# Attention and two expert layers on one core: head 1's clusters behind the first scores, row sums from ScalarE's accumulator

## The diff under test

Five things change.

The clusters of head 1 leave the prologue. On DVE `clusters(1)` runs at g = -1 after `maximum(1)`; on PE `logits(1)` after `scores(1)` and `turn_one_hot(1)` in step 0; on ACT `mask_rows_out(1)` in step 0. The first half of `logits(2)` moves from tile 0 to tile 1.

The arithmetic of the centroids: DVE makes the squares and their sum, ACT the root, and ACT the two scaled copies that were L596 and L597. The tables of the root and of the exponential are called up early by an instruction on a small tile each.

Memsets: only those that head 0 needs come first; those of QQ[1] and KK[1] go behind the copies of the turned centroids, and SP waits for them ahead of `move_mask(1)`. SP loads v of head 0 ahead of head 0's moves.

The row sums come from the accumulator output of the exponential. `denom` has a column for it and one set once to 1e-9; `invert(h)` runs in tile 5 of the head itself and waits for the exponentials only. The column of ones leaves v: 192 and 128 columns.

```diff
@@ attention
-        v_cut = [sb(f"v_cut{s}", [P, T, VW], BF16) for s in range(2)]
+        v_cut = [sb(f"v_cut{s}", [P, T, 3 * D], BF16) for s in range(2)]
-        denom = [sb(f"denom{s}", [P, T], F32) for s in range(2)]
+        denom = [sb(f"denom{s}", [P, T, 2], F32) for s in range(2)]
+        total = [sb(f"total{s}", [P, T], F32) for s in range(2)]
@@ sync
             load_qk(1)
+            load_v(0)
             sp.wait_ge(cleared, 2)
             move_hi(0)
             move_lo(0)
             move_mask(0)
-            load_v(0)
             load_qk(2)
             move_hi(1)
             move_lo(1)
+            sp.wait_ge(cleared, 3)
             move_mask(1)
@@ scalar
+                if t == 0 and h >= 2:
+                    act.wait_ge(inverse, 2 * (h - 1))
                 nc.scalar.activation(as_banks(p_exp[g % PX][:, :]), both(s_ps[g % 2]), ACT.Exp,
-                                     bias=neg_max[:, g % PB:g % PB + 1]).then_inc(exp_done, 1)
+                                     bias=neg_max[:, g % PB:g % PB + 1],
+                                     accum_out=denom[h % 2][:, t, 0:1]).then_inc(exp_done, 1)
...
-            act.wait_ge(cent_in, 16)
-            nc.scalar.activation(sq[:, :], cn[:, :], ACT.Square, accum_out=cstat[:, 0:1]).then_inc(cent_sq, 1)
-            act.wait_ge(cent_sq, 1)
-            nc.scalar.activation(cstat[:, 1:2], cstat[:, 0:1], ACT.Sqrt).then_inc(cent_sq, 1)
+            act.wait_ge(cleared, 1)
+            nc.scalar.activation(exp_table[:, 0:1], mask_scale[32:64, 0:1], ACT.Sqrt)
+            act.wait_ge(cent_step, 2)
+            nc.scalar.activation(cstat[:, 1:2], cstat[:, 0:1], ACT.Sqrt).then_inc(cent_root, 1)
+            nc.scalar.activation(exp_table[:, 1:2], mask_scale[32:64, 0:1], ACT.Exp)
             cut_high(0)
-            act.wait_ge(const_in, 16)
-            nc.scalar.activation(exp_table[:, :], ident[:, 0:1], ACT.Exp)
-            act.wait_ge(cleared, 2)
+            act.wait_ge(cent_step, 7)
+            for i in range(2):
+                ins = copy(cn2[:, D * i:D * (i + 1)], cn[:, :], scale=cstat[:, 5:6])
+            ins.then_inc(cent_sq, 1)
             cut_high(1)
             mask_rows_out(0)
-            mask_rows_out(1)
...
+                    if g == 0:
+                        mask_rows_out(1)
@@ vector
             def invert(h):
-                dve.wait_ge(pv_out, T * (h + 1))
+                dve.wait_ge(exp_done, T * (h + 1))
-                V.tensor_reduce(denom[s][:, :], pv_sb[s][:, :, 3 * D:VW + 1], AX.X, ALU.add).then_inc(inverse, 1)
+                V.tensor_reduce(total[s][:, :], denom[s][:, :, :], AX.X, ALU.add).then_inc(inverse, 1)
...
-            for s in range(2):
-                V.memset(QQ[s][64:P, 1, :].bitcast(F32), 0.0)
-                V.memset(KK[s][64:P, 1, :].bitcast(F32), 0.0)
+            V.memset(QQ[0][64:P, 1, :].bitcast(F32), 0.0)
+            V.memset(KK[0][64:P, 1, :].bitcast(F32), 0.0).then_inc(cleared, 1)
...
+            dve.wait_ge(cent_in, 16)
+            chain(V.tensor_tensor(sq[:, :], cn[:, :], cn[:, :], ALU.mult))
+            chain(V.tensor_reduce(cstat[:, 0:1], sq[:, :], AX.X, ALU.add))
             dve.wait_ge(qk_in[0], 32)
...
-            V.tensor_scalar(cn2[:, 0:D], cn[:, :], cstat[:, 5:6], None, ALU.mult)
-            chain(V.tensor_scalar(cn2[:, D:2 * D], cn[:, :], cstat[:, 5:6], None, ALU.mult))
...
+            V.memset(QQ[1][64:P, 1, :].bitcast(F32), 0.0)
+            V.memset(KK[1][64:P, 1, :].bitcast(F32), 0.0).then_inc(cleared, 1)
+            for s in range(2):
+                V.memset(denom[s][:, :, 1:2], 1e-9)
             clusters(0)
-            clusters(1)
             for g, h, t, real in steps():
...
+                if g == -1:
+                    clusters(1)
...
-                    if t == LAG and h >= 1:
-                        invert(h - 1)
+                    if t == T - 1:
+                        invert(h)
             start.top(dve, 0, 0)
-            invert(HEADS - 1)
@@ tensor
-                    mm(pv_ps[:, 0:VW], p_hi[g % PB][:, kt, :], vc[:, kt, :], start=kt == 0, stop=False)
+                    mm(pv_ps[:, 0:3 * D], p_hi[g % PB][:, kt, :], vc[:, kt, :], start=kt == 0, stop=False)
...
-            pe.wait_ge(cent_step, 6)
+            pe.wait_ge(cent_sq, 1)
...
-            logits(1)
-            turn_one_hot(1)
...
+                if g == -1:
+                    logits(1)
                 if real:
                     turn(g, 1)
-                    if t == 0 and h + 2 < HEADS:
+                    if g == 0:
+                        turn_one_hot(1)
+                    elif t == 0 and h + 2 < HEADS:
...
-                        logits(h + 2, TH, T)
+                        logits(h + 2, TH if h else 0, T)
```

More of the change, by code:

```diff
@@ L170, in attention @@
         neg_max = sb("neg_max", [P, PB], F32)
-        denom = [sb(f"denom{s}", [P, T], F32) for s in range(2)]
+        denom = [sb(f"denom{s}", [P, T, 2], F32) for s in range(2)]
+        total = [sb(f"total{s}", [P, T], F32) for s in range(2)]
         recip = [sb(f"recip{s}", [P, T], F32) for s in range(2)]
-        pv_sb = [sb(f"pv_sb{s}", [P, T, VW + 1], F32) for s in range(2)]
+        pv_sb = [sb(f"pv_sb{s}", [P, T, 3 * D], F32) for s in range(2)]
         x_rows = [sb(f"x_rows{s}", [P, T, 2 * D], F32) for s in range(2)]
@@ L185, in attention @@
         sq = sb("sq", [P, D], F32)
-        exp_table = sb("exp_table", [P, 1], F32)
+        exp_table = sb("exp_table", [32, 2], F32)
         g_col = sb("g_col", [P, a["g_ln"].shape[1]], F32)
@@ L208, in attention @@
         mask_moved = [sem(f"mask_moved{s}") for s in range(2)]
+        one_hot_set, cent_root = sem("one_hot_set"), sem("cent_root")
         cleared, cent_step, cent_sq, cent_tr, cent_ready, ident_cut = (
@@ L403, in low_dense @@
                                  ALU.subtract).then_inc(dense_step, 1)
-            Gp.memset(one_hot[:, :, :, :], 0.0).then_inc(cleared, 1)
+            Gp.memset(one_hot[:, :, :, :], 0.0).then_inc(one_hot_set, 1)
             cut_low(0)
@@ L469, in weighted_out @@
                     act.wait_ge(norm_step, NORM * (h - 1))
-                copy(pv_sb[h % 2][:, t, 0:VW], pv_ps[:, 0:VW]).then_inc(pv_out, 1)
+                copy(pv_sb[h % 2][:, t, :], pv_ps[:, 0:3 * D]).then_inc(pv_out, 1)
             def x_out(n, i):
@@ L538, in marks @@
                     dve.wait_ge(oht_full, h)
+                else:
+                    dve.wait_ge(one_hot_set, 1)
                 mine = lg_eq[:, :, :].rearrange("p (t s) c -> p t s c", s=2)
@@ L562, in invert @@
                 s = h % 2
-                dve.wait_ge(pv_out, T * (h + 1))
+                dve.wait_ge(exp_done, T * (h + 1))
                 if h >= 2:
                     dve.wait_ge(norm_step, NORM * (h - 1))
-                V.tensor_reduce(denom[s][:, :], pv_sb[s][:, :, 3 * D:VW + 1], AX.X, ALU.add).then_inc(inverse, 1)
+                V.tensor_reduce(total[s][:, :], denom[s][:, :, :], AX.X, ALU.add).then_inc(inverse, 1)
                 dve.wait_ge(inverse, 2 * h + 1)
-                V.reciprocal(recip[s][:, :], denom[s][:, :]).then_inc(inverse, 1)
-            for s in range(2):
-                V.memset(QQ[s][64:P, 1, :].bitcast(F32), 0.0)
-                V.memset(KK[s][64:P, 1, :].bitcast(F32), 0.0)
+                V.reciprocal(recip[s][:, :], total[s][:, :]).then_inc(inverse, 1)
             V.memset(mask_scale[0:32, :], -FAR)
[L574 to L578, removed]
+            V.memset(mask_scale[32:64, :], 1.0).then_inc(cleared, 1)
+            V.memset(cent_w[:, :, :], 0.0)
+            V.memset(QQ[0][64:P, 1, :].bitcast(F32), 0.0)
+            V.memset(KK[0][64:P, 1, :].bitcast(F32), 0.0).then_inc(cleared, 1)
             step = [0]
@@ L584, in chain @@
                 dve.wait_ge(cent_step, step[0])
+            dve.wait_ge(cent_in, 16)
+            chain(V.tensor_tensor(sq[:, :], cn[:, :], cn[:, :], ALU.mult))
+            chain(V.tensor_reduce(cstat[:, 0:1], sq[:, :], AX.X, ALU.add))
             dve.wait_ge(qk_in[0], 32)
             V.tensor_scalar(qk[0][0:D, :], qk[0][0:D, :], SCALE, None, ALU.mult).then_inc(q_scaled, 1)
-            dve.wait_ge(cent_sq, 2)
+            dve.wait_ge(cent_root, 1)
             chain(V.tensor_scalar(cstat[:, 2:3], cstat[:, 1:2], 1e-30, None, ALU.max))
@@ L595, in _ @@
             chain(V.reciprocal(cstat[:, 5:6], cstat[:, 5:6]))
-            V.tensor_scalar(cn2[:, 0:D], cn[:, :], cstat[:, 5:6], None, ALU.mult)
-            chain(V.tensor_scalar(cn2[:, D:2 * D], cn[:, :], cstat[:, 5:6], None, ALU.mult))
             dve.wait_ge(const_in, 16)
             V.tensor_copy(ident16[:, :], ident).then_inc(ident_cut, 1)
-            dve.wait_ge(cent_tr, 1)
             for i in range(2):
+                dve.wait_ge(cent_tr, 1)
                 V.tensor_copy(cent_w[D * i:D * (i + 1), :, C * i:C * (i + 1)],
                               misc[D * i:D * (i + 1), 0:P].rearrange("p (h c) -> p h c", c=C)).then_inc(cent_ready, 1)
```

(13 more changed lines are left out.)

1 line of the change is left out of this document (removed).

## The computation

```python
# q, k, v: (2, 8, 768, 64); centroids: (8, 16, 64)
c_n = centroids / (norm(centroids) + 1e-6)
q_assign = argmax(q_n @ c_n.T);  k_assign = argmax(k_n @ c_n.T)
scores = where(q_assign[:, None] == k_assign[None, :], scale * q @ k.T, -1e9)
attn = exp(scores - max(scores))
attn = attn / (sum(attn) + 1e-9)
x = attn @ v                    # then rows of 512 = 8 heads of 64
# a dense layer (x @ w_in, h * softmax(h), layer norm, @ w_out),
# then an expert layer that sends each row to one of 8 experts
```

## Baseline

| | |
|---|---|
| median of 3 runs | 717.92 us (714.87 to 720.31) |
| the profiled execution | 717.02 us, span 715.2 us |
| busy: PE, PEld | 636.6 us (89%), 570.7 us (80%) |
| busy: DVE, ACT, POOL | 432.9 us (61%), 397.0 us (56%), 294.8 us (41%) |
| attention | from the start to about 300 us |
| instructions | 12775 |

### One profiled run, no edit

How to read it: one execution, slowest core, us unless ns; L and a number is a source line. 1 busy time by engine, 2 the same in 40 slices (tenths; PEclk the granted TensorE clock), 3 DMA queues, 4 the chain that set the end, 5 groups by cost and what they waited for, 6 DMA issues and landing times. The chain is left out here.

```text
span 715.2 us, 12775 instructions
## 1 busy us (share of the span) xinstructions
PE 636.6 (89%) x4596; PEld 570.7 (80%) x4596; DVE 432.9 (61%) x788; ACT 397.0 (56%) x671; POOL 294.8 (41%) x277
## 2 busy tenths in 40 slices
PE   2799999999999999789999998726998999999993
PEld 1799989898989899578888887615897988888982
DVE  6588888888888887356646546162563326545620
ACT  3488888887878788345454454202454335444520
POOL 3447676767876857357321000012123030341221
PEclk9999999999999999989999999956999999999997
DMA  5746565545464430073110000008666255666310
GB/s 124 214 113 155 129 159 127 141 113 150 123 163 120 111 90 2 0 245 139 45 47 26 15 30 16 29 20 292 208 210 197 83 182 192 233 206 209 110 35 12
DMA packets 37379, 86.10 MB, mean 120 GB/s; under 512 B 6719, under 2 KB 8895, under 8 KB 37314
## 3 DMA queue, kind: packets, MB, share of 16 engines
q1 hardware_dynamic: 33474, 75.78, 36.0%
q0 software_dynamic: 3840, 9.45, 3.9%
HBM read 53.74 MB, written 12.58 MB: 93 GB/s over the span
## 5 line engine op out<-in xcount | busy, mean ns | idle before, releaser
L557 DVE TENSOR_TENSOR p_lo<-lnt_ps,p_hi 128x384 f16<-128x384 f32 x192 | 104.6, 547 | 29.4 <-ACT p_hi L433 29.3
L433 ACT ACTIVATE p_hi<-lnt_ps 128x384 f16<-128x384 f32 x192 | 91.6, 489 | 50.7 <-PE lnt_ps L675 48.0
L552 DVE TENSOR_REDUCE neg_max<-h_ps 128x1 f32<-128x768 f32 x96 | 91.4, 952 | 20.7 <-PE h_ps L664 20.5
L675 PE MATMUL lnt_ps<-consts,p_exp 128*128 128x128 f32 x576 | 93.1, 277 | 7.6 <-DVE p_lo L557 5.7
L687 PE MATMUL one_ps<-v_cut,p_hi 128*128 128x193 bf16 x576 | 92.0, 248 | 0.7 <-ACT pv_sb L433 0.7
L664 PE MATMUL h_ps<-KK,QQ 128*128 128x384 f32 x384 | 91.9, 362 | 0.0
L1260 POOL DMA_INDIRECT out<-x_t,info x24 | 24.3, 1013 | 160.5 <-ACT x_t L1269 124.8
L688 PE MATMUL one_ps<-v_cut,p_lo 128*128 128x129 bf16 x576 | 89.5, 219 | 0.0
L455 ACT ACTIVATE p_exp<-h_ps,neg_max 128x768 f32<-128x768 f32 x96 | 86.4, 900 | 1.7 <-DVE neg_max L552 1.7
L675 PEld LDWEIGHTS lnt_ps<-consts,p_exp 128*128 128x128 f32 x576 | 69.7, 144 | 19.0 <-issue 12.7
L664 PEld LDWEIGHTS h_ps<-KK,QQ 128*128 128x128 f32 x384 | 63.4, 192 | 0.2 <-issue 0.2
(11 more groups left out here) (225 smaller groups left out, 1676.7 us busy)
## 6 DMA issues: line engine op xcount, KB each, us to landing
w_raw<-in_w SPq DMA_DIRECT2D x40, 512.0 KB, 5.1
x_t<-in_w SPq DMA_DIRECT2D x24, 512.0 KB
QQ<-qk_hi SPq DMA_DIRECT2D x32, 192.0 KB, 3.2
KK<-qk_hi SPq DMA_DIRECT2D x32, 192.0 KB, 3.7
qk<-in_qT SPq DMA_DIRECT2D x16, 192.0 KB, 3.7
qk<-in_kT SPq DMA_DIRECT2D x16, 192.0 KB, 4.4
QQ<-qk_lo SPq DMA_DIRECT2D x16, 192.0 KB, 4.0
KK<-qk_lo SPq DMA_DIRECT2D x16, 192.0 KB, 4.1
```

Of the source, the lines that this page charges most:

```text
L433: return nc.scalar.activation(out, in_, ACT.Copy, **kw)
L552: V.tensor_reduce(neg_max[:, g % PB:g % PB + 1], both(s_ps[g % 2]), AX.XY, ALU.max, negate=True).then_inc(max_done, 1)
L557: V.tensor_tensor(p_lo[g % PB][:, TH * i:TH * (i + 1), :], t_ps[i][:, 0:HALF].rearrange("p (k q) -> p k q", q=P), p_hi[g % PB][:, TH * i:T ...
L675: ins = nc.tensor.transpose(t_ps[i][:, P * k:P * (k + 1)], p_exp[g % PX][:, P * kt:P * (kt + 1)], ident)
```

## A guess before measuring

TensorE, busy 97.02 of 100 us in the steady loop, was taken to set the pace. Terms -3.1 - 6.0 + 0.3 - 0.4 - 0.6 = -9.8 took 717.0 to 707.2, with 0.9 for the median 708.1, said as 708; range 703 to 718.

## On the chip

Change in run time: -1.6%.

| | before | after |
|---|---|---|
| median | 718.7 us (714.87 to 720.31, 4 runs) | 707.59 us (705.71 to 708.04, 4 runs) |
| ratio | | 0.984 [0.9813, 0.9867] |
| profiled execution, span | 717.02, 715.2 | 708.04, 706.3 |
| first scores, first low half | 24.43, 29.17 | 18.30, 25.54 |
| one head in the steady loop | 16.62 | 16.00 |

The prediction held: 708.0 was said, inside 703 to 718, and faster by over 1% was the likeliest of the three. A head's length here is the time from one start of `cut_low` to the next. The last line of the table is the end of attention; there the profiled executions stand 11.26 us apart, the medians 11.1.

The account below looks back on a forecast made before the run.

Parts of the forecast that it names:

- Step 1: Prologue up to the first scores: they start at 18.3 instead of 24.43, 6.1 us earlier; bad end 20.7.
- rival B: Prologue gives nothing: cast stands behind L352, marks behind the second L352; sum -6.7, 711 us; chance 0.12.
- Step 2: Prologue behind the first scores: first low half at 25.6 against 29.17, less 0.5 still owed by TensorE; sum -3.1 us.
- Step 3: Attention loop, VectorE: moving invert and GpSimd's earlier list gain 0.48 us in seven heads, 0.45 in six; sum -6.0.
- Step 4: Loop, marks against GpSimd's scale_q: second mark probably stands behind L344, ending near 57.75, hidden from TensorE; charge 0.
- The sum that went with the rule (724): Rival in the loop: L344 holds the second mark for its whole length; sum +5.9, 724 us; chance 0.18.
- Step 5: Loop, ScalarE: 96 accumulator reads of 0.19 us, covered by idle time except in the first tiles; +0.3 us.
- Step 6: Attention products: 1152 lose one column each, worth 0 to 1.1 us; -0.4 taken.
- Step 7: End of attention: normalising earlier frees TensorE's 0.61 us wait for GpSimd's xs_lo; -0.6 us.

Follow-up runs that it names:

- the prologue alone: Changed kernel with row sums, product columns and invert put back as before, so only the prologue differs from the kernel before: 716.59 us, ratio 0.9972.
- the run where GpSimd waits: Changed kernel with one wait more: GpSimd's normalise starts only after the second instruction of tops; invert stays in the sixth tile: 709.0 us.
- the run with scale_q first: Changed kernel with GpSimd's scale_q(h + 3) moved ahead of cut_v(h + 1): 708.64 us.
- the last experiment: Changed kernel with the reduction of firsts moved to tile 4 and, in even heads, the comparison of tops moved to tile 3: 704.78 us, ratio 0.9793.

## Looking back

### Why the prediction was right, point by point

**Step 1, first scores: right.** 18.3 said, 18.30 measured, and each stage of it within 0.15: the copies done at 7.35 for 7.2 (0.59 long for 0.5), the logits at 8.64 for 8.6, the marks done at 13.42 for 13.5. The cast's 0.1 us of room was the 0.09 of the rows above, and it came out the good way each time; rival B's condition showed in no run, its mechanism did in the run with the copies on VectorE.

**Step 2, the first low half: its time right, its worth not.** 25.6 said, 25.54 measured, 3.63 earlier. But the end of attention gets only 2.2 of it (the prologue alone). The term that failed is the charge of 0.5 for what TensorE still owes there, which is 1.4. Two things are in it. The work of heads 1 and 2 now stands inside head 0, the 15.85 and 16.63 above. And TensorE ran at the slow rate behind the first scores: logits 2.60, where I had taken 2.2, and four scores 1.63. Before, it was at the full rate at 29.49; with head 1's clusters first, 3.3 us earlier with its scores, the logits at 27.46 still took 1.33 for six. So an earlier start is partly spent on slower work. How the 1.4 is split between the two is not settled, but the rate alone could be all of it: in the run where GpSimd waits, with this same prologue, TensorE was at full rate by 22.85, and the fourth `cut_low` stood 1.54 earlier than in after.

**Step 3, the loop: right in place, a little low in size.** I had 0.30 for invert and 0.18 for GpSimd's list, cut to 0.45 in six heads by a cap. The runs show 0.53 in the mean over twelve heads, 0.23 of it GpSimd's list; the 0.30 for invert is the part left over and has no run of its own. L537 takes 0.50, where I had taken 0.59. The waits for p_lo fell to 1.9, not to 1, since each is still 0.16.

**Step 4, the marks against L346: cost right at 0, for half the reason.** I had let the second mark stand behind L344. Both marks got through: 0.53 for the pair, ended at 55.14, 0.20 inside L346, which took 2.19 instead of 2.13. The second mark started 0.05 us ahead of L346, and so in each of twelve heads (0.05 or 0.06). Had it stood behind, it would have ended, by the run with scale_q first, 1.04 into L346, at 55.98, and the transposes of the one-hot, 0.15 behind it as in the prologue (13.42 and 13.57), at 56.13 and not at 55.87. That is an estimate of up to 0.26 a head, 3 us in twelve heads: the charge of 0 came out by those 0.05 us, which is luck, and not because there was room.

The Trainium skill (SBUF — State Buffer, Who interferes with whom) has a VectorE instruction with two SBUF inputs or in a two-port mode and a GpSimd instruction that reads SBUF exclude each other for the whole instruction, and the one that issues first goes first. GpSimd's L354, with two inputs, agrees: it held the second copy 1.79 and the marks 2.04 us. Its L346, with one input and a scalar, does not: in the run with scale_q first a comparison ended 1.09 us before it. The measurement decides here. The sum that went with the rule (724) missed by 16 us, but in the kernel after the marks stood ahead of L346, so it is the run with scale_q first, not the total, that speaks against the rule.

**Step 5, the reads: hidden in the loop,** as said, and paid in the first tiles only, as said too. 0.3 was charged; the run without the reads gives 0.9 at most, some 0.6 without what TensorE's rate gave it, so the charge was too small.

**Step 6, the columns: mis-sized.** 0.4 said, at most 1.1; 2.1 measured in one execution, 1.0 of it in the loop. A second way gives 1.15 for the loop: the accumulator and the columns together, from the prologue alone to invert late, where the reads cost nothing. I priced a column by the slowest row of long matmuls and took the low end "as matmuls overlap"; the pairs' spacing shows 3.9 ns for one column each, twice the top of my bound (0.95 ns times 2 is 1.9), and 576 pairs of that are 2.2 us.

**Step 7, xs_lo: right.** The wait of 0.61 is gone:

```profile
276.80 1.98 PE L121 MATMUL h_ps<-w_in_hi,xs_lo 128*128 128x512 f32 x8
```

**The sum,** by the chain before, prologue alone, invert in the third tile, after: 2.19 + 0.82 + 8.25 = 11.26. The forecast had 3.1 for the first, 0.1 for the second (0.4 of columns less 0.3 of reads), 6.6 for the third (the loop and xs_lo), 9.8 in all. The first was 0.9 too much, the others 0.7 and 1.65 too little, so errors of both signs met, and the total came out nearer than its terms; that part of the hit is luck. Of the 1.65, 0.4 is the loop (6.41 from the fourth to the last `cut_low`), 0.45 TensorE's rate in the first head, and the rest lies behind the last `cut_low`, where I hadn't carried the loop's gain on.

### What to carry to other kernels

A sum from the accumulator saves little by itself; what pays is that it is there earlier, so that a small step in a full stretch of the engine that TensorE waits for can go where that engine is idle, and that the queue behind it (here GpSimd's) gets free. When the pacing engine is 97% busy, read its few short waits and spread the list of the engine that it waits for over more tiles: 0.53 us a head was most of this gain, and 0.2 more a head the further 2.2 us of attention that the version with `firsts` split brought. And look at the width of many small matmuls: here one odd column more in each product of a pair cost 3.9 ns, and two columns more 2.8.

### What the runs showed of the hardware

GpSimd's instruction with two tensor inputs (128 partitions of 768) held VectorE's instructions until it ended, for up to its 1.8 us; behind the one with a scalar, 2.13 us long, a cast ended 0.90 us after its start and a comparison 1.03 to 1.04, in twelve heads. Before there was only the row of the cast.

An odd width costs more than its column: 142.2 ns a pair at 193 and 129, 141.1 at 194 and 130, 138.3 at 192 and 128.

TensorE's rate behind the first scores differs between executions. The granted clock is shown as 1.00 in the whole prologue, yet the same four scores take 1.63 or 0.94 us. 0.69 us over 1,536 columns is 0.45 ns a column, about what lies between one column a cycle at 1.2 and at 2.4 GHz (0.42). With scale_q first it ran fast from head 1's logits on:

```profile
18.35 2.90 PE L675 MATMUL h_ps<-KK,QQ 128*128 128x384 f32 x8 [3.89 <-DMA KK<-mask_rows]
...
21.04 1.47 PE L652 MATMUL one_ps<-cent_w,qk 128*128 128x32 f32 x12
```

In after, the logits took 2.60 and full rate came by 27.47; with invert late and in the last experiment by 29.4. Ahead of the first scores TensorE had stood idle for 3.90 us in all of these. The first low half is at 24.46 with scale_q first and at 25.54 in after, and the fourth `cut_low` is 1.54 earlier in the run where GpSimd waits than in after, so up to 1.5 us and more of a single execution is this. The Trainium skill (TensorE: Matmul & The Clock Gate, Part 1) says that TensorE starts at the lower rate after standing idle, that the moment of the change varies, and that the record of the clock is unreliable on trn2; the rows agree with each. So differences of under 2 us are read from the length of a head, not from the end of attention.
